# A fused attention and expert kernel: the opening with two key units in flight, the mean row of w_out from eight products on TensorE, and the experts' tables in another order

### What is the reference?

```python
def sm_attn(qq, kk, vv):                      # scores scaled by 1/8, row softmax
    s = scale * np.matmul(qq, kk.transpose(0, 1, 3, 2))
    ...
p_packed = sm_attn(p, k, v)                   # 8 batches, 8 heads, 32 rows of p over 576 keys
out = sm_attn(q, p_packed, p_packed)          # 576 queries over the 32 packed rows
x = out.transpose(0, 2, 1, 3).reshape(4608, 512)
h = x @ w_in                                  # 512 -> 1024
solu = h * softmax(h)
ln = (solu - mu) / np.sqrt(var + 1e-06) * g_ln
x = ln @ w_out                                # 1024 -> 512
logits = x @ w_gate                           # 8 experts; each row goes to the largest
h = np.maximum(xe @ w1[e], 0.0)
out[mask] = gate_w[mask, None] * (h @ w2[e])
```

### Which lines change?

The mean row of w_out is made by eight products on TensorE that accumulate in one bank (`out_mean(n)`, two each), with a matrix `g_mean` of the gains over 1024 that GpSimd fills at the start; `sum_rows` is gone. The lists of all engines are put in another order for the opening: the scores of unit 1 go ahead of the rest of unit 0, and the transposes of w_out, the gates' products and the parts of tile 0's product with w_out are interleaved with tiles 0 to 2. The transposes of w_out and the gates use one bank in place of two to four. The queries of tile 0 are loaded behind w_out. In the tables, the tiles' rows are made first, and the experts' order after them. The diff, cut:

```diff
-        w_sum = sb("w_sum", [P, D], F32, at=hbuf_at)
-        w_scaled = sb("w_scaled", [P, D], F32, at=hbuf_at + D * 4)
-        wg_t = sb("wg_t", [P, F], F32, at=hbuf_at + F * 4)
+        g_mean = sb("g_mean", [P, KF, P], F32, at=zr_at)
...
+        ys_at = offset[0]
         ys = sb("ys", [P, 2, YC], F32)
+        wg_t = sb("wg_t", [P, F], F32, at=ys_at)
...
-            return (6, 4, 0, 2)[u] if u < HP else 6
+            return (4, 6, 0, 2)[u] if u < HP else 6
...
-            load_q(0)
             for n in range(4):
                 sp.dma_start(raw_out[:, 2 * n:2 * n + 2, :],
                              w_moe[:, WIN + n * CH:WIN + (n + 1) * CH].rearrange("p (k c) -> p k c", k=2)
                              ).then_inc(out_raw_in[n], 16)
+            load_q(0)
...
+            def gains():
+
+                po.wait_ge(small_weights_in, 32)
+                nc.gpsimd.tensor_scalar(g_mean[:], gln[:].unsqueeze(2).broadcast_to([P, KF, P]), 1.0 / F, None,
+                                        ALU.mult).then_inc(gains_set, 1)
...
-                po.wait_ge(mean_done, 1)
...
+            gains()
             for n in range(4):
                 in_lo(n)
-            for k in range(3):
-                sum_rows(k)
             probs(0)
-            for k in range(3, KF):
-                sum_rows(k)
             probs(1)
-            out_lo(0)
-            out_lo(1)
+            for n in range(4):
+                out_lo(n)
+            probs(2)
             factor(0)
-            out_lo(2)
-            probs(2)
-            out_lo(3)
             po.wait_ge(numbers_cast, 10)
             other_batch()
             for t in range(2, NT):
...
                 nc.scalar.activation(w_out_t[:, :, k * P:(k + 1) * P],
-                                     ps[:, 4 + 2 * (k % 2), :].rearrange("p (a b) -> p a b", a=KD),
+                                     x_ps.rearrange("p (a b) -> p a b", a=KD),
                                      ACT.Copy).then_inc(out_t_act, 1)
 
-            def gates():
-                act.wait_ge(gates_done, 1)
-                nc.scalar.activation(wg_t[:].rearrange("p (a b) -> p a b", a=2), ps[:, 6:8, :],
-                                     ACT.Copy).then_inc(gates_kept, 1)
+            def gates(h):
+                act.wait_ge(gates_done, h + 1)
+                nc.scalar.activation(wg_t[:, h * 512:(h + 1) * 512], x_ps, ACT.Copy).then_inc(gates_kept, 1)
...
-                if t == 0:
-                    act.wait_ge(mean_done, 1)
...
+                if t == 0:
+                    act.wait_ge(mean_done, 1)
...
+                if t < 2:
+                    act.wait_ge(gates_turned, 2)
...
             k_exp(0)
+            in_hi(0)
             k_et(0)
-            in_hi(0)
             k_exp(1)
+            in_hi(1)
+            k_et(1)
             k_pt(0)
-            k_et(1)
-            in_hi(1)
-            first_m_hi(0)
             k_exp(2)
             k_pt(1)
+            in_hi(2)
             k_et(2)
-            in_hi(2)
+            first_m_hi(0)
+            k_exp(3)
+            in_hi(3)
+            k_et(3)
+            k_pt(2)
             first_m_hi(1)
-            k_exp(3)
-            k_pt(2)
-            k_et(3)
-            in_hi(3)
+            k_pt(3)
             first_m_hi(2)
-            k_pt(3)
             exp_s(0)
             first_m_hi(3)
+            a_hi(0)
             out_t(0)
+            exp_s(1)
             out_t(2)
-            a_hi(0)
+            out_hi(0)
+            exp_h(0)
+            out_hi(1)
             out_t(4)
+            a_hi(1)
+            squares(0)
+            z_hi(0)
+            out_hi(2)
             out_t(6)
-            exp_s(1)
-            exp_h(0)
-            gates()
-            out_hi(0)
-            squares(0)
-            a_hi(1)
-            z_hi(0)
+            z_raw(0)
+            out_hi(3)
             exp_s(2)
-            out_hi(1)
-            z_raw(0)
-            out_hi(2)
+            gates(0)
+            gates(1)
+            exp_h(1)
             copy_lt(0)
-            exp_h(1)
-            out_hi(3)
             k_exp(HP)
+            squares(1)
+            a_hi(2)
             k_et(HP)
-            a_hi(2)
-            squares(1)
             exp_l(0)
             copy_y(0)
...
-                dve.wait_ge(out_turned, KF)
+                dve.wait_ge(out_turned, k + 1)
...
-                dve.wait_ge(gates_turned, 1)
                 for i in range(2):
+                    dve.wait_ge(gates_turned, i + 1)
                     nc.vector.tensor_reduce(wog_g[:, 4 * i:4 * i + 4, :],
-                                            ps[:, 6 + i, :].rearrange("p (k d e) -> p k e d", k=4, d=KD)[:, :, 0:E, :],
+                                            x_ps.rearrange("p (k d e) -> p k e d", k=4, d=KD)[:, :, 0:E, :],
                                             AX.X, ALU.add).then_inc(gates_chain, 1)
...
             k_max(0)
             k_sum(0)
+            k_max(1)
             k_pp(0)
-            k_max(1)
+            k_sum(1)
             k_lo(0)
-            k_sum(1)
             k_pp(1)
             k_max(2)
             k_lo(1)
+            k_sum(2)
+            k_max(3)
+            k_pp(2)
             first_m_lo(0)
-            k_sum(2)
-            k_pp(2)
-            k_max(3)
+            k_sum(3)
             k_lo(2)
+            k_pp(3)
             first_m_lo(1)
-            k_sum(3)
-            k_pp(3)
             k_lo(3)
             max_s(0)
-            first_m_lo(2)
+            first_m_lo(2, [0])
             sum_s(0)
-            first_m_lo(3)
+            first_m_lo(2, [1])
+            first_m_lo(3, [0])
+            a_lo(0)
+            first_m_lo(3, [1])
+            max_s(1)
             out_t(1)
-            out_t(3)
-            a_lo(0)
-            out_t(5)
-            out_t(7)
-            max_s(1)
-            max_h(0)
             center(0)
             center(1)
             sum_s(1)
+            center(2)
+            out_t(3)
+            max_h(0)
+            center(3)
+            center(4)
             solu(0)
             row_sum(0)
-            gate_weights()
-            center(2)
-            center(3)
-            gate_center()
             a_lo(1)
+            center(5)
+            out_t(5)
             max_s(2)
-            for k in range(4, KF):
-                center(k)
+            center(6)
+            out_t(7)
+            center(7)
             z_lo(0)
             max_h(1)
-            k_max(HP)
+            gate_weights()
+            gate_center()
             sum_s(2)
-            pick(0)
             solu(1)
             row_sum(1)
+            k_max(HP)
             a_lo(2)
+            pick(0)
             k_sum(HP)
             k_pp(HP)
             for t in range(2, NT):
...
-            def expert_order(e):
+            def tile_rows(e):
 
                 for x in range(2):
                     link(nc.vector.tensor_copy(cnt2[:, x, :], g_ps[:, RK0:RK0 + E]))
                 link(nc.vector.tensor_copy(cnt, turned(cnt2, e)))
-                link(nc.vector.tensor_copy(ident_e, turned(ids, e)))
                 link(nc.vector.tensor_scalar(it_p[:], iota_r[:, 0:NT], float(P), None, ALU.mult))
                 link(nc.vector.tensor_tensor(cmp[:], it_p[:].unsqueeze(1).broadcast_to([P, E, NT]),
                                              cnt.unsqueeze(2).broadcast_to([P, E, NT]), ALU.is_lt))
                 link(nc.vector.tensor_reduce(tiles_e, cmp[:], AX.X, ALU.add))
+                link(nc.vector.tensor_tensor_scan(ends, ones_t[:], tiles_e, 0.0, ALU.mult, ALU.add))
+                link(nc.vector.tensor_scalar(tab_x[:, E + 1:E + 2], tl[:, 2, E - 1:E], -1.0, None, ALU.add))
+                link(nc.vector.tensor_tensor(starts, ends, tiles_e, ALU.subtract))
+                link(nc.vector.tensor_scalar(rows_e, starts, -float(P), None, ALU.mult))
+                link(nc.vector.tensor_tensor(rows_e, rows_e, turned(base, e), ALU.add))
+                link(nc.vector.tensor_tensor(lt_e[:], it, by_tile(ends), ALU.is_lt))
+                link(nc.vector.tensor_tensor(ge[:], it, by_tile(starts), ALU.is_ge))
+                link(nc.vector.tensor_tensor(lt_e[:], lt_e[:], ge[:], ALU.mult))
+                link(nc.vector.tensor_scalar(ge[:], it, float(P), None, ALU.mult))
+                link(nc.vector.tensor_tensor(ge[:], ge[:], by_tile(rows_e), ALU.add))
+                link(nc.vector.tensor_tensor(ge[:], ge[:], lt_e[:], ALU.mult))
+                link(nc.vector.tensor_reduce(tb[:], ge[:], AX.X, ALU.add))
+                nc.vector.tensor_copy(tab_e[:, 3, :], tb[:]).then_inc(tile_rows_known, 1)
+
+            def expert_order(e):
+
+                link(nc.vector.tensor_copy(ident_e, turned(ids, e)))
                 link(nc.vector.tensor_scalar(some, tiles_e, 1.0, None, ALU.min))
                 link(nc.vector.tensor_tensor_scan(ends_o, ones_t[:], some, 0.0, ALU.mult, ALU.add))
```

(149 more changed lines are left out.)

### What did one profiled run look like?

The page is one execution under the profiler, slowest core; times in us unless marked ns, Lnnn a source line. Parts: engine busy times, 40 slices in busy tenths (PEclk is TensorE's granted clock), DMA queues, the critical chain, the costliest instruction groups (busy, mean ns, idle before and its releaser), DMA issues.

```text
span 1026.8 us, 20085 instructions
## 1 busy us (share of the span) xinstructions
PE 979.1 (95%) x5694; PEld 787.4 (77%) x5695; DVE 515.2 (50%) x1227; ACT 441.6 (43%) x805; POOL 302.7 (29%) x653
## 2 busy tenths in 40 slices
PE   5779999999999999999989999999999999999995
PEld 2557777777787777887868788888888888888884
DVE  2658665766766756777754722243252523422221
ACT  3536466655655555655652422242252423322221
POOL 2754222222232212355562212212122211222111
PEclk9879999999999999999999999999999999999998
DMA  9402232211233211521104831134151421111110
GB/s 340 164 11 83 83 93 94 85 64 61 92 103 93 84 42 43 192 56 53 31 32 128 310 107 41 41 96 159 41 204 43 162 92 41 41 41 45 47 41 31
DMA packets 64761, 92.63 MB, mean 90 GB/s; under 512 B 42945, under 2 KB 45121, under 8 KB 64705
## 3 DMA queue, kind: packets, MB, share of 16 engines
q1 hardware_dynamic: 55584, 61.96, 18.8%
q0 software_dynamic: 9120, 29.97, 8.6%
HBM read 70.37 MB, written 21.54 MB: 90 GB/s over the span
## 4 chain that ended last, share of the span: by engine, by line
PE 89%; POOL 3%; issue 2%; DVE 2%; ACT 2%; DMA 1%; SPq 0%; POOLq 0%; ACTq 0%; DVEq 0%
PE ps L1448 20%; PE ps L1542 19%; PE ps L1621 19%; PE ps L1455 8%; PE ps L1513 7%; PE ps L1522 3%; PE ps L1484 3%; PE ps L1563 2%; PE ps L1423 2%; PE ps L1441 2%; PE ps L1403 2%; POOL w_scaled L466 1%; PE ps L1412 1%; POOL w_sum L468 1%; DMA qb<-y_sorted 1%
## 5 line engine op out<-in xcount | busy, mean ns | idle before, releaser
L1542 PE MATMUL ps<-w_out,zr 128*128 128x512 f32 x864 | 226.1, 406 | 2.5 <-ACT w_out L654 2.5
L1448 PE MATMUL ps<-W,xr 128*128 (+1 forms) x912 | 219.4, 396 | 4.3 <-POOL small L604 2.8
L1621 PE MATMUL ps<-W,zr 128*128 (+1 forms) x912 | 217.2, 394 | 0.7 <-ACT zr L877 0.4
L1448 PEld LDWEIGHTS ps<-W,xr 128*128 128x128 f32 x912 | 169.5, 189 | 39.0 <-DVE xr L1202 2.8
L1621 PEld LDWEIGHTS ps<-W,zr 128*128 128x128 f32 x912 | 168.4, 188 | 34.9 <-DVE yb L1219 0.7
L1542 PEld LDWEIGHTS ps<-w_out,zr 128*128 128x128 f32 x864 | 153.1, 188 | 40.1 <-issue 6.9
L1202 DVE TENSOR_TENSOR xr<-ps,xr 128x512 fp32r<-128x512 f32 x39 | 27.0, 691 | 166.8 <-ACT xr L866 166.7
L871 ACT ACTIVATE hbuf<-ps 128x1024 f32<-128x1024 f32 x38 | 39.0, 1027 | 166.2 <-PE ps L1448 159.2
L480 POOL TENSOR_TENSOR small<-half 128x1 f32<-128x1 f32 x78 | 17.3, 221 | 315.4 <-DVE yb L1219 190.2
L877 ACT ACTIVATE zr<-ps 128x512 fp32r<-128x512 f32 x76 | 41.3, 595 | 155.2 <-PE ps L1455 155.2
L1219 DVE TENSOR_SCALAR yb<-ps,gate 128x512 f32<-128x512 f32 x38 | 28.5, 751 | 114.6 <-PE ps L1621 113.9
(11 more groups left out here) (224 smaller groups left out, 1411.9 us busy)
## 6 DMA issues: line engine op xcount, KB each, us to landing
raw_e<-w_exp SPq DMA_DIRECT2D x48, 512.0 KB, 5.5
qb<-y_sorted POOLq DMA_DIRECT2D x40, 257.0 KB, 3.0
vb<-v_t SPq DMA_DIRECT2D x16, 640.0 KB, 5.3
kb<-k_t SPq DMA_DIRECT2D x16, 576.0 KB, 4.3
qb<-q_t SPq DMA_DIRECT2D x144, 64.0 KB, 2.8
y_sorted<-pad SPq DMA_DIRECT2D x8, 257.0 KB, 3.5
raw_in<-w_moe SPq DMA_DIRECT2D x4, 512.0 KB, 9.8
raw_out<-w_moe SPq DMA_DIRECT2D x4, 512.0 KB, 8.3
```

What stands on the lines that cost most here:

```text
L1448: mm = nc.tensor.matmul(dst, lhs[:, a, k * P:(k + 1) * P], rhs(b, cols), start=(first and n == 0), stop=(last and n == 2))
L1542: mm = nc.tensor.matmul(y_ps, zr[:, a, k * P:(k + 1) * P], w_out[:, b, k * D:(k + 1) * D], start=(n == 0), stop=(n == 3 * KF - 1))
L1621: mm = nc.tensor.matmul(y_ps, zr[:, a, k * P:(k + 1) * P], of(b, KD * F + k * D), start=(n == 0), stop=(n == 3 * KF - 1))
```

### How long did it take before?

| what | before |
|---|---|
| time, median of 3 runs (lowest, highest) | 1030.32 us (1029.41, 1030.49) |
| the profiled execution: its own time, its span | 1028.5 us, 1026.8 us |
| TensorE matmul busy | 979.1 us, 95% of the span, 5694 instructions |
| TensorE weight load, VectorE, ScalarE, GpSimd busy | 77%, 50%, 43%, 29% |
| mean granted TensorE clock | 0.986 |
| first product of tile 0 with M, of tile 1, of tile 2 (start) | 52.27, 70.99, 88.89 us |
| chain that ended last | PE 89%, POOL 3%, issue 2%, DVE 2%, ACT 2%, DMA 1% |

### Faster or slower?

The kernel now needs 0.91% less time.

The changed kernel takes 1020.52 us (median of 4 runs, 1019.27 to 1022.38) against 1030.17 us before (4 runs, 1029.41 to 1030.49). The ratio is 0.9909 with a 95% interval of 0.9891 to 0.9927: 9.4 us less. The profiled execution took 1019.27 us, its span is 1017.6 us (1026.8 before), TensorE is busy for 96% of it, and the mean granted clock is 0.990 (0.986 before).

The account below looks back on a forecast made before the run. TensorE was taken to bound the kernel, gapless from about 80 us. Of 25.4 us removable in the opening, 6.5 us for the mean's products and 8 us of stalls leave 11 us: 1019.5 us, 8 in 10 between 1013.5 and 1025.5.

Parts of the forecast that it names:

- Where to look: The opening, where most of the change acts: between 40 and 80 us TensorE is busy for only 26.8 of 40 us.
- all behind tile 2 moved up as a block: Everything after the start of tile 2's products with M moves up together, since nothing there waits for the opening.
- 11 were added up: Net gain in the opening: 25.4 us removable, less 6.5 us for the mean's products and 8 us, leaves 11 us.
- the tables, put down as a loss of up to 0.5 us: At the experts' tables little happens: TensorE waits only 0.31 us for VectorE, and the reordering may cost up to 0.5 us.
- 13.2 us of idle time between 40 and 80 us: In the opening TensorE stands idle for 13.2 of these 40 us, counted as removable.
- 6.7 us of waits for the units' exponentials: Each of the four opening units leaves TensorE waiting for its exponentials, 6.7 us in all, counted as removable.
- 5.5 us of low clock: Between 40 and 80 us TensorE's granted clock of 0.61 to 0.90 costs another 5.5 us, counted as removable.
- 6.5 us for the mean's products: Cost of seven more products for the mean on TensorE: at most 7.8 us, taken as 6.5 us.
- 8 us of new stalls with the rest of the low clock: Estimated opening cost of copy waits in the shared bank, gaps from restarting short chains, and remaining low clock: 8 us.
- at 78: Start of tile 2's products with M, at 88.89 us before, should fall to about 78 us.
- The step that fell short: In the opening, taking the chain off GpSimd and filling TensorE's waits makes 25.4 us removable.
- The rival: One-bank round trips between three engines stall TensorE and hold its clock down: 20 us, not 8; about 1032 us; slower 0.05.

### Why was the prediction right, and where its reasoning fell short?

The forecast was 1019.5 us (1013.5 to 1025.5), and 1020.52 us was measured, 9.4 us less than before by the ratio (0.9909, 0.9891 to 0.9927). Where to look was right: the opening gave 8.0 us of it in the profile, and all behind tile 2 moved up as a block until the turn to the experts. That the number came out within 1 us is luck in part: the opening gave 8 us where 11 were added up, and the tables, put down as a loss of up to 0.5 us, gave 1.2 to 1.3 us.

**Main cause.** The gain in the opening is made by the order of the engines' lists: two units in flight, the mean row early and used early, and short steps filled with longer work. Two units in flight alone on the old kernel took 1023.85 us (0.9948): 5.4 us less, more than half of the whole. In the changed kernel, tile 0's products with M start 8.5 us sooner (52.27 to 43.75 us), with six of the eight transposes of w_out now behind them; 1 to 2 us of this are a lucky start, since two other kernels with the same lists up to there begin at 45.8 and 47.2 us. Yet the way from tile 0 to tile 2 stays about as long as it was (36.62 us before, 37.19 after), since the transposes and the gates' chain of short steps are filled with tile 1 and with pieces of tile 0's product with w_out. With the gates' work and the last transposes of w_out in one block ahead of tile 1, that way took 43.79 us and the kernel 1028.7 us, a ratio of 0.9988; with the sum chain alone put back on GpSimd the kernel took 1031.7 us, 1.0015. Either one undone takes the gain away, so in this order both are needed. Neither makes it alone: the eight products alone on the old kernel gave 1029.45 us (1.0005), and with two units in flight 1026.1 us (0.9957), no better than the units alone. What two units in flight are worth in the changed kernel wasn't tried.

**The sum, term by term.** Removable were said to be 13.2 us of idle time between 40 and 80 us, 6.7 us of waits for the units' exponentials and 5.5 us of low clock; against them stood 6.5 us for the mean's products and 8 us of new stalls with the rest of the low clock. The products cost 6.48 us more (7.60 against 1.12), as said. TensorE's idle time up to tile 2 fell by 9.2 us (29.03 to 19.83): the wait for the mean (3.25 us) and the later one for w_out's high part (2.47 us) are gone, the gates' waits fell from 3.1 to 0.25 us and those for exponentials from 6.7 to 1.5, while the waits for copies of w_out grew from 4.9 to 7.0 us and one of 2.4 us for the keys of unit 1 is new. The low clock of 40 to 80 us, counted as the prediction counts it, cost 5.5 us before and 2.4 after (6.92 us busy at 0.66), so 3.2 us came back. Another 1.2 us came from a start that was faster by chance in the trace of after. All in all the trace of after needs 11 us, in place of 8, for new stalls and what stays of idle time and low clock. That term was an estimate without a row behind it, and it is the one that was too small: tile 2 starts at 80.9 us, not at 78.

**The step that fell short is the reason given: "The change takes the chain off GpSimd and fills the waits with the other unit and with the mean's products."** Filling the waits with the other unit held, as the 5.4 us show. But taking the chain off a busy GpSimd frees nothing by itself. With the eight products alone the mean was there 12.7 us sooner (48.8 against 61.5 us), and w_out's centring started at 62.3 us in place of 61.6, since it still stood behind tile 0's maximum in VectorE's list; the 3.25 us wait was gone, but the products delayed tile 0 by 5.0 us. What turns the early mean into time is that the change centres w_out ahead of that maximum (at 45.4 us) and gives TensorE other work between the short steps. The prediction doesn't name either of them as a source of the gain.

**The rival was near.** Round trips through one bank that stall TensorE and hold its clock down were priced at 12 us over the forecast. In the changed kernel the waits for copies of w_out cost 7.0 us (5.4 us for ScalarE's, 0.7 and 0.9 us for VectorE's), of which 3.1 us are one wait for a copy that stands behind an exponential in ScalarE's list. With the block ahead of tile 1, where the round trips have no other work between them, the granted clock was 0.64 for 27.5 us, the way from tile 0 to tile 2 grew by 6.6 us (3.95 us of busy time, 2.65 us of idle time), and the whole change was worth 1.2 us.

**The tables had the wrong sign.** They were to cost up to 0.5 us, judged by TensorE's wait of 0.31 us for VectorE. But the table of the tiles' rows also holds up GpSimd's load of tile 3's rows. With it made first, the load goes out 3.1 us sooner and tile 3's first product with the experts' weights starts 1.6 us sooner, of which 1.2 to 1.3 us remain. In the traces, the stretch from the experts' first product to that of tile 3 takes 26.5 to 27.5 us in five kernels with the old tables and 25.6 us in three with the new ones. With the tables alone put back the time rose by 1.3 us, less than that comparison's uncertainty.

**Left open:** the old kernel with the eight products and two units in flight gained 4.4 us, the changed kernel without the tables' 1.3 us gains 8.1. How these last 3.7 us divide among the spread of the gates' work, the early centring, the loads of w_out ahead of the queries and the place of the mean's products among the units isn't told by these runs, since the parts lean on one another and both figures are uncertain by 1.5 us or more.

### What carries over to other kernels?

Where four engines work through fixed lists, a value that comes earlier is worth nothing until the lists behind it use it earlier (here 12.7 us earlier, and no gain): look in each consumer's list for what stands in front of it. A chain of short steps that bounces between engines through one bank cost twice here, by its waits and by the low clock at which its own products then ran, so spread it among long products that need nothing from it. Undo a part of the changed kernel and also do it alone on the old one: here the two gave opposite answers (11 us and nothing), and both were needed. Before calling a table or a small chain harmless by its largest wait, follow every engine that it releases, a load issued by a third engine above all.

### What did the runs show of the hardware?

TensorE reaches its full speed after the start at a moment that differs between executions with the same work. The products that pack the first unit, and those of the second, in the changed kernel:

```profile
15.21 1.31 PE L1426 MATMUL ps<-vb,eT 128*64 128x128 f32 x20 [0.85 <-ACT eT L658]
...
18.07 1.31 PE L1426 MATMUL ps<-vb,eT 128*64 128x128 f32 x20 [0.69 <-ACT eT L658]
```

In the kernel with the old tables, whose opening is the same:

```profile
15.25 2.40 PE L1421 MATMUL ps<-vb,eT 128*64 128x128 f32 x20 [0.85 <-ACT eT L658]
...
19.77 2.40 PE L1421 MATMUL ps<-vb,eT 128*64 128x128 f32 x20 [0.64 <-ACT eT L658]
```

The same 20 products take 1.31 us in one and 2.40 us in the other. That is the ratio, about 1.8, of the transposes at the full clock and at the lower of the two, 1.2 GHz (0.60 and 1.12 us), so I read it as the lower clock, though the profile's column for the granted clock says 1.00 there in both traces. Of all eight traces only that of the changed kernel has the first unit's products at 1.31 us; in two both units' take 2.40 us. Tile 0 starts 3.4 us later there (47.16 against 43.75 us) and tile 2 2.9 us later. The executions of this one kernel spread over 5.3 us (1018.75 to 1024.05 us), so two single traces can't settle a microsecond of the opening; distances between two marks behind it repeat more closely (25.58, 25.58 and 25.62 us at the turn to the experts). The Trainium skill, page "TensorE: Matmul & The Clock Gate", Part 1, says that the number of slow matmuls at a kernel's start varies from run to run of the same kernel, and these traces, of kernels with the same opening, agree. It puts the loss under 1% of a span; here 3.4 us are 0.3% of the span, but a third of the gain that was to be measured.

A product of full float32 data costs 3.6 times as much as one of the high and low parts: two products of the mean, which the trace counts as four instructions, take 1.88 us, 0.94 us for each, against 2.09 us for the eight products of tile 0 with M, 0.26 us for each. The Trainium skill, page "FP8 and Floating Point Precision", section "TensorE Precision Notes", speaks of four passes for true FP32; the ratio of 3.6 here is a little below that.
